# Moving SBUF buffers of a fused attention and two-expert-layer kernel to start addresses that are multiples of 512 bytes

### What does this kernel compute?

```python
# x: [4, 8, 512, 64], state: [4, 8, 32, 64]
a = softmax(scale * x @ state.T);  xread = a @ state          # per batch and head
a2 = softmax(scale * state @ x.T); sread = a2 @ x
y = concatenate([xread, sread], axis=2)                        # -> 2304 rows of 512
h = y @ w_in                                                   # w_in 512 x 2048
g = h * tanh(softplus(h))
y = g @ w_out                                                  # w_out 2048 x 512
e = argmax(normalise(y) @ normalise(expert_emb).T / tau)       # 8 experts
gate = softmax(...)[e]
out = gate * (relu(y @ w1[e]) @ w2[e])                         # w1 512 x 1024, w2 1024 x 512, rows of one expert
```

### What does the change do?

The base of the first buffer is rounded up to 512 bytes, not to 64, which puts it 384 bytes higher, from 128 bytes past a multiple of 512 to a multiple. The buffer ysb, whose 8,320 bytes per partition are 16 times 512 and 128 more, is moved from before ww to behind gl. In the buffers laid over others for the second half, yg (2,080 bytes) goes from first to behind hsb, and hh comes before hsb. No instruction and no wait is changed. Start addresses per partition, as the remainder by 512:

| buffers | before | after |
|---|---|---|
| WH, WL, raw, Ah, Al, gz, gzh, gzl, SC, AF, stBD | 128 | 0 |
| ww, rr, qq, gh, gl, hl, yT3, hh_end, hl_end | 256 | 0 |
| yh, yl, hsb, hh | 160 | 0 |
| yg | 128 | 0 |
| ysb | 128 | 0 |
| yz and all buffers behind it | 256 and on | 128 lower |

```diff
-        top = [-(-nc.sbuf_base // 64) * 64]
+        top = [-(-nc.sbuf_base // 512) * 512]
...
         stBD = sb("stBD", [P, B, 2 * HG, P])
-        ysb_at = top[0]
-        ysb = sb("ysb", [P, ST, ROW])
         pb_at = top[0]
         ww = sb("ww", [P, 2, 2, S])
...
         gl = sb("gl", [P, 2, 2, S], F32R)
+        ysb_at = top[0]
+        ysb = sb("ysb", [P, ST, ROW])
         sh_at = top[0]
...
         put = overlay(late_at)
-        yg = put("yg", [P, ROW])
         yh = put("yh", [P, KT, P], F32R)
         yl = put("yl", [P, KT, P], F32R)
+        hh = put("hh", [P, FT, P], F32R)
         hsb = put("hsb", [P, FE])
-        hh = put("hh", [P, FT, P], F32R)
+        yg = put("yg", [P, ROW])
         tI = put("tI", [1, TT, E])
```

### Where does the old version spend its time?

How to read it: one execution, slowest core, us unless ns; L and a number is a source line. 1 busy time by engine, 2 the same in 40 slices (tenths; PEclk the granted TensorE clock), 3 DMA queues, 4 the chain that set the end, 5 groups by cost and what they waited for, 6 DMA issues and landing times.

```text
span 659.3 us, 12456 instructions
## 1 busy us (share of the span) xinstructions
PE 643.2 (98%) x4182; PEld 496.7 (75%) x4183; DVE 440.0 (67%) x694; ACT 388.0 (59%) x501; POOL 59.3 (9%) x85
## 2 busy tenths in 40 slices
PE   8899989999999999999999999999999999999996
PEld 7677757777786777776678788788888888888884
DVE  6999999997879689775769669635522632271271
ACT  3889769887577887687876472534421621361260
POOL 4100000000300002000003131100100100100101
PEclk9999999999999999999999999999999999999998
DMA  9805365200524001434000823744501441163140
GB/s 274 269 2 182 110 164 187 65 2 2 175 83 128 1 0 53 143 127 128 0 1 34 279 74 122 263 161 161 174 32 48 175 147 48 48 215 120 48 159 6
DMA packets 35303, 72.73 MB, mean 110 GB/s; under 512 B 5651, under 2 KB 5651, under 8 KB 35264
## 3 DMA queue, kind: packets, MB, share of 16 engines
q1 hardware_dynamic: 27568, 56.66, 26.7%
q0 software_dynamic: 3040, 9.13, 3.5%
q10 hardware_dynamic: 4656, 6.40, 3.1%
HBM read 60.92 MB, written 12.16 MB: 111 GB/s over the span
## 4 chain that ended last, share of the span: by engine, by line
PE 61%; DVE 18%; issue 12%; ACT 6%; DMA 2%; POOL 1%; ACTq 0%; DVEq 0%; POOLq 0%
PE PS L781 17%; PE PS L810 17%; PE PS L674 11%; PE PS L619 4%; PE PS L790 3%; DVE qq L1560 2%; DVE ww L1548 2%; DVE qq L1543 2%; ACT ww L1091 2%; PE PS L571 1%; DVE gl L1566 1%; PE PS L555 1%; PE PS L762 1%; DMA yg<-by_expert 1%; PE PS L587 1%
## 5 line engine op out<-in xcount | busy, mean ns | idle before, releaser
L674 PE MATMUL PS<-WH,gh 128*128 128x512 f32 x256 | 104.7, 409 | 3.2 <-DVE WL L1415 1.9
L674 PE MATMUL PS<-WL,gh 128*128 128x512 f32 x256 | 101.6, 397 | 0.0
L674 PE MATMUL PS<-WH,gl 128*128 128x512 f32 x256 | 101.5, 397 | 0.0
L1193 ACT ACTIVATE hh<-PS 128x512 fp32r<-128x512 f32 x40 | 21.9, 595 | 91.3 <-PE PS L790 88.1
L1642 DVE TENSOR_TENSOR WL<-raw,WH 128x1024 f32 (+1 forms) x48 | 56.0, 1220 | 19.2 <-ACT WH L1173 18.7
L810 PE MATMUL PS<-WH,hh 128*128 (+1 forms) x160 | 65.3, 408 | 0.0
L674 PEld LDWEIGHTS PS<-WH,gh 128*128 128x128 f32 x256 | 48.5, 190 | 21.9 <-issue 8.4
L810 PE MATMUL PS<-WH,hl 128*128 (+1 forms) x160 | 63.1, 394 | 0.0
L810 PE MATMUL PS<-WL,hh 128*128 (+1 forms) x160 | 62.8, 393 | 0.0
L1661 DVE TENSOR_SCALAR osb<-PS,gid 128x512 f32<-128x512 f32 x21 | 15.7, 750 | 66.8 <-PE PS L810 66.8
L1173 ACT ACTIVATE WH<-raw 128x1024 f32 (+1 forms) x48 | 47.5, 1053 | 20.0 <-issue 7.5
(11 more groups left out here) (278 smaller groups left out, 1244.6 us busy)
## 6 DMA issues: line engine op xcount, KB each, us to landing
raw<-in_w SPq DMA_DIRECT2D x48, 512.0 KB, 4.3
raw<-in_w_in SPq DMA_DIRECT2D x36, 512.0 KB, 5.1
yg<-by_expert ACTq DMA_DIRECT2D x22, 260.0 KB
raw<-in_w_out SPq DMA_DIRECT2D x8, 512.0 KB, 6.5
by_expert<-junk SPq DMA_DIRECT2D x1, 2080.0 KB, 9.7
wr<-in_w_in SPq DMA_DIRECT2D x4, 512.0 KB, 9.8
x_0a<-in_x SPq DMA_DIRECT2D x8, 128.0 KB, 4.3
x_1a<-in_x SPq DMA_DIRECT2D x8, 128.0 KB, 5.7
```

The source lines that it names most:

```text
L674: mm = pe.matmul(PS[:, 2 + t, :], a[:, v % 2, e, t * P:t * P + P], w[:, 8 + p, e * 512:e * 512 + 512], start=(p == 0 and e == 0 and i == 0 ...
L1193: a.activation(hidden(end)[0][:, 4 * j:4 * j + 4, :], PS[:, 3 + j, :].rearrange("p (k m) -> p k m", k=4), ACT.Copy).then_inc(hh_rdy, 1)
```

### How fast was the old version?

| | |
|---|---|
| device time, median of 3 | 660.49 us |
| the three times | 661.11, 660.49, 660.12 us |
| span of the profiled execution | 659.3 us |
| TensorE matmul busy | 643.2 us, 98% of the span, 4182 instructions |
| TensorE weight load busy | 496.7 us, 75% |
| VectorE busy | 440.0 us, 67% |
| ScalarE busy | 388.0 us, 59% |
| GpSimd busy | 59.3 us, 9% |
| chain that ended last | PE 61%, DVE 18%, issue 12%, ACT 6%, DMA 2% |

### What happened to the run time?

The edit saved 0.76% of the run time.

| | before | after |
|---|---|---|
| device time, median of 5 runs each | 660.88 us | 655.69 us |
| range | 660.12 to 661.11 | 655.26 to 655.86 |
| ratio, 95% interval | | 0.9924 [0.9912, 0.9936] |
| span of the profiled execution | 659.3 us | 653.5 us |
| TensorE matmul busy | 643.2 us | 636.3 us |

The kernel became 5.2 us faster, 0.76%. VectorE and ScalarE are as busy as before, and the number of instructions is the same, 12,456. What changed is how closely TensorE's matmuls follow one another.

What follows compares the result with a forecast made beforehand. The prediction took TensorE, busy for 98% of the span, to bound the kernel. Since it held that no address removes the extra 19 ns a matmul, its terms summed to 0 us, giving 660.3 us, range 657.5 to 661.8 us.

Steps and rivals of the forecast that it cites:

- TensorE bounds the kernel, and only its pace is at stake.: Whole kernel: TensorE is busy for 98% of the span; with only addresses changed, time moves only if an instruction's duration does.
- About 19 ns of each matmul, 232 less 213 for 512 columns at the full clock, are extra: Float32r matmuls in Y, PA, PB: about 19 ns over 213 come from the form with its weight load; no address removes them.
- A plain float32 matmul from raw: Plain float32 matmuls with moving tile in raw: 430 ns, twice 213 and 3 more, so starting 128 bytes past costs no extra.
- Stationary tiles at 160 and at 256 bytes past a multiple of 512: Matmuls with gh, gl, yh, yl, hh, hl: 397, 395, 394 ns, spacing equal within 1 ns, so starts cost nothing; sum 0 us.
- The three groups of matmuls compared stand for all.: The groups with stationary gh and gl, yh, yl and hh, or hl served as the evidence that different starts cost nothing.
- If straddling a 512-byte boundary were the cause: Some 2,180 float32r matmuls would save up to 19 ns each, 42 us; half gives about 640 us; faster by over 0.2%: 0.24.
- New collisions with VectorE or ScalarE, +1 ns a matmul.: TensorE's reads collide with VectorE's or ScalarE's: 1 ns a matmul adds 2.2 us, 662.7 us; slower by over 0.2%: 0.12.

### Why was the prediction wrong?

Four products come up here: H and Y, the first and the second layer of the first half, and PA and PB, the two layers of an expert in the loop of the second half. Their moving tiles lie in the weights WH and WL, except that H streams its attention maps and holds the weights still.

The main cause of the measured outcome: the reordering of the buffers brought the stationary tiles of Y, PA and PB to a multiple of 256 bytes from the start of their moving tiles, and with that a float32r matmul of 512 columns, once its group has settled, follows the one before it after 227 ns and not 231 to 234. With the reordering alone, and all these operands still 128 bytes past a multiple of 512, the kernel took 656.01 us; with the base moved to a multiple of 512 alone it took 661.06 us, beside 660.86 for the kernel before. With the new order but the weights 128 bytes away from the stationary tiles' remainder it took 661.38 us.

I forecast 660.3 us, with a range of 657.5 to 661.8 and a chance of 0.64 for no difference; measured were 655.69 us. Point by point:

- *TensorE bounds the kernel, and only its pace is at stake.* Right. The busy times of VectorE and ScalarE moved by no more than 0.5 us, and the gain arose where the chain is all matmuls: 3.4 of the 5.8 us of span in 17 turns of the expert loop, at 12.26 us a turn where there had been 12.46.
- *About 19 ns of each matmul, 232 less 213 for 512 columns at the full clock, are extra and belong to the float32r form, which no address removes.* Right as a reading, wrong as one term. The extra has two parts: about 5 to 7 ns depend on addresses, and about 14 (227 - 213) stayed in every kernel tried.
- *A plain float32 matmul from raw, also 128 bytes past a multiple, is only 3 ns over its 427, so that start costs nothing.* Its conclusion on the absolute start was borne out: 128 bytes past is as good as a multiple, 656.01 us. It could say nothing on float32r: these plain matmuls stayed 429 ns apart whether their two operands were 0, 128 or 192 bytes from each other, so the effect that made the gain does not show in them.
- *Stationary tiles at 160 and at 256 bytes past a multiple of 512 have the same spacing within 1 ns, so starts cost nothing, and the change is worth 0 us.* This is the step that failed. Both had been compared by their own starts. Taken from the moving tiles at 128, they are 32 and 128 bytes away, and both distances belong to the slow kind. The comparison held two slow cases and no fast one. It also took the average over a group of 24; settled, the three slow products differ by up to 2 ns (Y 232.5, PA 233.3, PB 231.5), and all of them are well above 226.7.
- *The three groups of matmuls compared stand for all.* They didn't, and a fast case lay in the profile before. H (L619), with both operands 128 bytes past a multiple, had a mean of 390 ns for its matmuls of Ah and WL where the three groups compared had 394 to 397, and its starts lie 227 ns apart from the eighth matmul of a group on. A group of the same shape and type with a shorter mean was the lead to follow, and the prediction left it out.
- *If straddling a 512-byte boundary were the cause, up to 42 us, about 640 us for half of it.* A gain was given a chance of 0.24 and this as its only cause, and the cause was another: with every operand still 128 bytes past a multiple of 512 the gain was all there. The size was off too: 5 to 7 ns in a settled matmul, and less on average. In most groups Y and PB run their first ten matmuls at about 231 ns in either kernel, so PB's 24 gained 0.08 us (5.57 to 5.49) and PA's, which settle from the fourth place on in the loop, 0.13 (5.59 to 5.46). That is 4.4 ns a matmul, and 19 was four times too much. Of the 2,180 matmuls counted, 384 are H's, which were fast already, and the first 97 us, bound by VectorE and ScalarE, gave 0.1 us.
- *New collisions with VectorE or ScalarE, +1 ns a matmul.* Not seen. The means of the two engines' costliest groups stay as they were (1220 and 1219 ns for VectorE's split of the weights, L1642; 595 and 597 ns for ScalarE's hh, L1193), and PA's settled matmuls are 226.7 ns apart in the kernel after whether the other engines work or not.

Why the distance matters was not measured directly. What the runs show is that an effect of one operand's address against the other's exists in float32r matmuls at the full clock, and that it is there with VectorE, ScalarE and GpSimd idle (PA 233.3 ns before, 226.7 after). The float32r matmuls of this trace, each behind a weight load, never came under an average of 226.7 ns in settled stretches. The plain float32 ones of 512 columns came to 429 ns, near twice that figure.

### What carries over to other kernels?

For a long stream of float32r matmuls of 512 columns with a new stationary tile each time, lay the stationary and the moving buffers so that their starts differ by a multiple of 256 bytes; a buffer with rows of 520 float32 elements (2,080 bytes, 32 more than a multiple of 256) ahead of it is enough to spoil this, and padding or moving that one buffer mends it, while rounding everything to a large multiple isn't needed. When judging an address effect, compare the operands' distance as well as their own starts, and look in the profile for a group of the same shape whose mean is a little shorter: 2% on the busiest engine, 390 against 397 ns, was the clue. Then size the gain by the stretches in which that engine bounds the time.

### What did the runs show that I had not expected?

- A distance of 256 bytes is as good as 0 (226.7 to 226.8 ns settled), and 32, 64 and 128 are slow (233.3 to 233.4 ns at 32 and 64, 232.5 to 233.6 at 128, where a product has one distance alone). So 256 fits as the period and 128 or a smaller part of it doesn't. The distance of 192, tried in one kernel, is slow only in part, at 229.8 ns, though 64 is slow in full, so it may matter which of the two operands lies ahead. Distances that are not multiples of 32 were not tried.
- Behind other kinds of matmuls, such as plain float32 and transposes, the float32r stream doesn't settle at once: in Y, PA and PB the first distance is 314 to 320 ns in the median, and those of the next nine have a mean of about 231 ns in Y and PB even at a good distance. PA behind the loop's transposes of hsb settles after three. That isn't the order of its kinds alone: the one PA group of the kernel after that stands behind transposes of another buffer took ten. The nine groups of Y and PA that follow float32r matmuls directly had 226 to 227 ns from the first distance on. What sets the length of the start was not tried.
- At the clock's lower level the effect of the distance doesn't show: Y's matmuls were 426 to 427 ns apart there both in the kernel before, at distance 128, and in the kernel after, at distance 0 (seven distances each).
- At a bad distance the spacing isn't merely longer but goes in patterns. The kernel with the weights at 128 and the stationary tiles at 0 alternates 229 and 237 ns in PB.
